# Attention and two MLPs on one core: the bias inside the score matmuls, value products in two groups a pair

## The diff under test

- The three parts of the cumulative sums are now f32r and go through DRAM into rows 64 to 66 of a copy of K (`kcum`); rows 0 to 63 of it are a copy of the high part of K by DMA. The matmul with the low part of Q takes `kcum`, and the low part of Q has ones in the added rows. The selector, its table and its matmul go.
- The mask is f32r, and one matmul adds it for both heads of a unit.
- `VALUES_AFTER`: the value products of units 0 and 1 come after unit 3, those of units 2 to 5 after unit 6. `values_tail`, the last 64 queries' products, comes right behind them, in its own pair.
- Q comes from the host in the padded layout of the tiles; GpSimd prepares it in two instructions and not four. VectorE's first work on the low part of K stands two chunks later.

```diff
@@ -20,9 +20,11 @@
 QT = 4
 TAIL = S - QT * P
 HALF = S // 2
-VOFF = [0, 128, 384, 768, 1280]
-VALL = VOFF[-1] + S
-QW = 2 * 512 + 4 * TAIL
+QMAIN = [0, 512 + 3 * TAIL]
+QTAIL = [512, 512 + TAIL]
+QW = 2 * S + TAIL
+CR = 3
+KR = D + CR
 CHUNK = 1024
 NWA, NWO, NWI, NWG = 8, 4, 4, 4
 RAWS = 2
@@ -51,15 +53,15 @@
 WIDTH = [sum(128 * (t + 1) if t < 4 else S for _, t, _ in u) for u in UNITS]
 POFF = [sum(WIDTH[:u]) for u in range(NU)]
 STAT = [0, 2, 4, 5, 6, 7, 8]
-VALUES_AFTER = {1: (0,), 2: (1,), 4: (2, 3), 6: (4, 5)}
+VALUES_AFTER = {3: (0, 1), 6: (2, 3, 4, 5)}
 NSTAT = 9
 BLOCKS = [sum(min(t, 3) + 1 for _, t, _ in u) for u in UNITS]
 PTOFF = [P * sum(BLOCKS[:u]) for u in range(NU + 1)]
 RT = PTOFF[NU] + P
 PTW = RT + P
-PREP = 5
+PREP = 3
 EARLY = 5
-CUM_STEPS = 12
+CUM_STEPS = 8
 
 TB = 4
 KLO_STEP = 1
...
 
-            kst, qhi, qlo = [], [], []
+            kst, kcum, qhi, qlo = [], [], [], []
             for i in range(2):
                 kst.append(sb(ph, f"kst{i}", [P, 2, S], f32r))
+                kcum.append(sb(ph, f"kcum{i}", [P, 2, S], f32r))
                 qhi.append(sb(ph, f"qhi{i}", [P, QW], f32r))
                 qlo.append(sb(ph, f"qlo{i}", [P, QW], f32r))
-            qraw = sb(ph, "qraw", [P, 2, S])
+            qraw = sb(ph, "qraw", [P, QW])
             kraw = [sb(ph, f"kraw{i}", [P, 2, S]) for i in range(2)]
             vv = [sb(ph, f"vv{i}", [P, 2, QT + 1, D]) for i in range(2)]
             with ExitStack() as pr:
                 sp = sb(pr, "sp", [32, S])
                 zer = sb(pr, "zer", [32, S])
                 cum = sb(pr, "cum", [32, S])
-                cb = sb(pr, "cb", [32, VALL], bf16)
             prob = sb(ph, "prob", [P, POFF[-1] + S + TAIL])
-            sel = sb(ph, "sel", [P, PAIRS * 2 * P], bf16)
-            cum3 = sb(ph, "cum3", [P, VALL], bf16)
-            maskd = sb(ph, "maskd", [P, P], bf16)
-            maskt = sb(ph, "maskt", [P, TAIL], bf16)
+            mraw = sb(ph, "mraw", [P, 3, TAIL])
+            maskd = sb(ph, "maskd", [P, 1, P], f32r)
+            maskt = sb(ph, "maskt", [P, TAIL], f32r)
             nmax = sb(ph, "nmax", [P, NSTAT])
             rsum = sb(ph, "rsum", [P, 2, NSTAT])
             rsume = sb(ph, "rsume", [P, NSTAT])
@@ -140,7 +141,7 @@
             rwide = sb(ph, "rwide", [P, 2 * QT, D])
             rmain = sb(ph, "rmain", [P, QT * P])
             with ExitStack() as pr:
-                rel = sb(pr, "rel", [32, VALL])
+                cparts = sb(pr, "cparts", [32, CR, S], f32r)
             pT = sb(ph, "pT", [P, PTW])
 
         with ExitStack() as ph:
...
@@ -237,11 +239,20 @@
 
             def load_q(p):
                 for dup in range(2):
-                    e.dma_start(qraw[64 * dup:64 * dup + 64, :, :], qT[p]).then_inc(q_loaded, 16)
+                    e.dma_start(qraw[64 * dup:64 * dup + 64, :], qT[p]).then_inc(q_loaded, 16)
 
             def load_k(p, par):
                 for dup in range(2):
                     e.dma_start(kraw[par][64 * dup:64 * dup + 64, :, :], kT[p]).then_inc(k_loaded[par], 16)
+
+            def load_kcum(p, par):
+
+                e.wait_ge(prep_step, PREP * p + 1)
+                e.dma_start(kcum[par][0:D, :, :].bitcast(f32), kst[par][0:D, :, :].bitcast(f32))\
+                    .then_inc(kcum_loaded[par], 16)
+                e.dma_start(kcum[par][D:KR, :, :].bitcast(f32),
+                            cum_dram[bass.ds(2 * p, 2), :, :].rearrange("h c s -> c h s"))\
+                    .then_inc(kcum_loaded[par], 16)
 
             def load_v(p, par):
                 e.dma_start(vv[par][:, :, 0:QT, :], v_main[p]).then_inc(v_loaded[par], 16)
@@ -272,8 +283,13 @@
             load_k(0, 0)
             for c in range(2, FT):
                 load_w0(c)
+                if c == 3:
+                    e.wait_ge(cum_step, CUM_STEPS)
+                    e.dma_start(cum_dram, cparts[:, :, :].bitcast(f32)).then_inc(cum_stored, 16)
             load_k(1, 1)
-            e.wait_ge(pool_step, 12)
+            e.wait_ge(cum_stored, 16)
+            load_kcum(0, 0)
+            e.wait_ge(pool_step, 9)
             load_v(0, 0)
             load_v(1, 1)
             e.dma_start(g_sb[:, :, 0], g).then_inc(g_loaded, 16)
...
@@ -289,6 +305,7 @@
                 if not isinstance(p, int) or p >= 2:
                     e.wait_ge(pv_all, p - 1)
                     load_v(p, par)
+                load_kcum(p + 1, 1 - par)
 
             for p in range(NWA):
                 load_pair(p, p % 2)
...
             for par in range(2):
-                step(e.memset(qhi[par][:, 1024 + TAIL:1024 + 2 * TAIL].bitcast(f32), 0.0))
-                step(e.memset(qlo[par][:, 1024 + TAIL:1024 + 2 * TAIL].bitcast(f32), 0.0))
+                step(e.memset(qlo[par][:, 0:QTAIL[1]].bitcast(f32), 1.0))
+                step(e.memset(qlo[par][:, QTAIL[1]:QTAIL[1] + TAIL].bitcast(f32), 0.0))
+                step(e.memset(qlo[par][:, QTAIL[1] + TAIL:QW].bitcast(f32), 1.0))
             settle()
             step(e.affine_select(out=ident[:, :], in_=ident[:, :], compare_op=ALU.not_equal, fill=1.0,
                                  base=0, pattern=[[-1, P]], channel_multiplier=1))
-            step(e.affine_select(out=identb[:, :], in_=identb[:, :], compare_op=ALU.not_equal, fill=1.0,
-                                 base=0, pattern=[[-1, P]], channel_multiplier=1))
-
-            step(e.affine_select(out=maskd[:, :], in_=maskd[:, :], compare_op=ALU.is_ge, fill=MASKED,
+            mdiag = mraw[:, 0:2, :].rearrange("p c n -> p (c n)")
+            step(e.affine_select(out=mdiag, in_=mdiag, compare_op=ALU.is_ge, fill=MASKED,
                                  base=0, pattern=[[-1, P]], channel_multiplier=1))
             for c in range(2):
                 settle()
-                step(e.affine_select(out=maskt[64 * c:64 * c + 64, :], in_=maskt[64 * c:64 * c + 64, :],
+                step(e.affine_select(out=mraw[64 * c:64 * c + 64, 2, :], in_=mraw[64 * c:64 * c + 64, 2, :],
                                      compare_op=ALU.is_ge, fill=MASKED, base=0, pattern=[[-1, TAIL]],
                                      channel_multiplier=1))
             settle()
 
             def ones(n):
-                return one[:, :, :].broadcast_to([P, 2, n])
+                return one[:, 0, :].broadcast_to([P, n])
+
+            step(e.tensor_tensor(identr[:, :], ident[:, :], ones(P), ALU.mult))
+            step(e.tensor_tensor(maskd[:, 0, :], mdiag, ones(P), ALU.mult))
+            e.tensor_tensor(maskt[:, :], mraw[:, 2, :], ones(TAIL), ALU.mult).then_inc(consts_ready, 1)
 
             def prep(p, par, i):
 
@@ -367,29 +384,12 @@
                                 ALU.mult).then_inc(prep_step, 1)
                 e.wait_ge(q_loaded, 32 * (p + 1))
                 q, l = qhi[par], qlo[par]
-                main = lambda x: x[:, 0:1024].rearrange("p (c n) -> p c n", c=2)
-                tail = lambda x: x[:, 1024:QW].rearrange("p (c n) -> p c n", c=2)[:, :, 0:TAIL]
-                rm, rt = qraw[:, :, 0:512], qraw[:, :, 512:S]
-                e.tensor_tensor(main(q), rm, ones(512), ALU.mult).then_inc(prep_step, 1)
-                e.tensor_tensor(tail(q), rt, ones(TAIL), ALU.mult).then_inc(prep_step, 1)
-                e.wait_ge(prep_step, count + 3)
-                e.tensor_tensor(main(l), rm, main(q).bitcast(f32), ALU.subtract).then_inc(prep_step, 1)
-                e.tensor_tensor(tail(l), rt, tail(q).bitcast(f32), ALU.subtract).then_inc(prep_step, 1)
+                e.tensor_tensor(q[:, :], qraw[:, :], ones(QW), ALU.mult).then_inc(prep_step, 1)
+                e.wait_ge(prep_step, count + 2)
+                e.tensor_tensor(l[0:D, :], qraw[0:D, :], q[0:D, :].bitcast(f32), ALU.subtract)\
+                    .then_inc(prep_step, 1)
 
             prep(0, 0, 0)
-
-            step(e.memset(sel[:, :], 0.0))
-            settle()
-            for part in range(3):
-                ins = (e.affine_select(out=sel[:, :].rearrange("p (h n) -> p h n", n=P),
-                                     in_=sel[:, :].rearrange("p (h n) -> p h n", n=P),
-                                     compare_op=ALU.not_equal, fill=1.0, base=-32 * part,
-                                     pattern=[[-1, 2 * PAIRS], [0, P]], channel_multiplier=1))
-                if part < 2:
-                    step(ins)
-                    settle()
-                else:
-                    ins.then_inc(consts_ready, 1)
 
             def split_w(n):
 
...
@@ -483,8 +483,9 @@
             w0_chunk(FT - 1, 1, True)
 
 
-            def scores(p, par, u):
+            def scores(p, par, i, u):
                 if u == 0:
+                    e.wait_ge(kcum_loaded[par], 32 * (i + 1))
                     e.wait_ge(prep_step, PREP * (p + 1))
                     e.wait_ge(klo_ready, p + 1)
 
@@ -496,32 +497,28 @@
                     e.wait_ge(exp_done[u - 4], p + 1)
                 else:
                     e.wait_ge(exp_done[3], p + 1)
```

(93 more changed lines are left out.)

## The program it belongs to

```python
# q, k, v: (4, 8, 576, 64), s: (4, 8, 576)
scores = q @ k.transpose(0, 1, 3, 2) / np.sqrt(64)
cum = np.cumsum(np.maximum(s, 0.0), axis=-1)
bias = -(cum[:, :, :, None] - cum[:, :, None, :])
scores = np.where(causal, -1000000000.0, scores + np.minimum(bias, 0.0))
attn = softmax(scores)                        # each sum + 1e-9
x = (attn @ v), as (2304, 512)
h = (x @ w1) * (x @ w2) @ w3                  # w1, w2: 512 x 1024, w3: 1024 x 1024
x = h @ w_out1                                # 1024 x 512
h = x @ w_in                                  # 512 x 1024
solu = h * softmax(h)
out = layernorm(solu) * g_ln @ w_out2         # 1024 x 512
```

## Baseline

| | |
|---|---|
| median of 3 (lowest, highest) | 806.59 us (804.94, 809.1) |
| the profiled execution: its time, its span | 810.8 us, 809.0 us |
| granted TensorE clock, mean of the span | 0.985 of full speed |
| TensorE busy, share of the span | 778.7 us, 96% |
| VectorE busy | 421.3 us, 52% |
| ScalarE busy | 271.1 us, 34% |
| GpSimd busy | 230.2 us, 28% |
| DMA, mean over the span | 59 GB/s |

### Its profile

The page is one execution under the profiler, slowest core; times in us unless marked ns, Lnnn a source line. Parts: engine busy times, 40 slices in busy tenths (PEclk is TensorE's granted clock), DMA queues, the critical chain, the costliest instruction groups (busy, mean ns, idle before and its releaser), DMA issues.

```text
span 809.0 us, 13289 instructions
## 1 busy us (share of the span) xinstructions
PE 778.7 (96%) x5078; PEld 685.5 (85%) x5094; DVE 421.3 (52%) x660; ACT 271.1 (34%) x604; POOL 230.2 (28%) x163
## 2 busy tenths in 40 slices
PE   7399989999999999999999999999899999999998
PEld 6278767787778799999999999999778888888886
DVE  4975677777776624122121211302786566566553
ACT  3014635555556532122131221312322232323222
POOL 5904887886646008100000000000760000000000
PEclk9689999999999999999999999999999999999999
DMA  7148545553443204100000000000100000000001
GB/s 218 40 155 248 148 129 147 151 143 102 117 102 88 68 1 156 53 1 1 0 0 0 0 0 0 0 1 1 46 7 14 26 18 21 26 26 13 26 26 40
DMA packets 23640, 47.61 MB, mean 59 GB/s; under 512 B 4640, under 2 KB 12832, under 8 KB 23488
## 3 DMA queue, kind: packets, MB, share of 16 engines
q1 hardware_dynamic: 23472, 45.18, 19.3%
q10 hardware_dynamic: 144, 2.10, 0.7%
HBM read 40.45 MB, written 6.82 MB: 58 GB/s over the span
## 4 chain that ended last, share of the span: by engine, by line
PE 90%; DVE 6%; DMA 2%; issue 1%; ACT 1%; SPq 0%; another core or an unknown queue 0%; ACTq 0%; DVEq 0%
PE ps L616 25%; PE ps L730 12%; PE ps L705 12%; PE ps L676 11%; PE ps L541 6%; PE ps L573 5%; PE ps L470 4%; PE ps L505 3%; PE ps L506 2%; PE ps L714 2%; PE ps L510 2%; DVE wb_lo L1094 1%; DVE rel L959 1%; PE ps L586 1%; PE ps L508 1%
## 5 line engine op out<-in xcount | busy, mean ns | idle before, releaser
L616 PE MATMUL ps<-x_hi,wa_hi 128*128 128x384 f32 x384 | 128.8, 335 | 0.2 <-issue 0.2
L616 PE MATMUL ps<-x_hi,wa_lo 128*128 128x384 f32 x384 | 128.3, 334 | 0.0
L616 PE MATMUL ps<-x_lo,wa_hi 128*128 128x384 f32 x384 | 128.3, 334 | 0.0
L1042 DVE TENSOR_TENSOR ab<-a_sb,ps 128x384 f32<-128x384 f32 x48 | 26.6, 554 | 187.8 <-ACT a_sb L818 187.8
L791 ACT ACTIVATE prob<-ps,nmax 128x128 f32<-128x128 f32 (+2 forms) x144 | 79.5, 557 | 90.8 <-DVE nmax L1008 90.8
L410 POOL TENSOR_TENSOR wb_hi<-raw,one 128x1024 fp32r<-128x1024 f32 x4 | 9.3, 2326 | 242.5 <-PE ps L616 242.2
L1008 DVE TENSOR_REDUCE nmax<-ps 128x1 f32<-128x384 f32 (+4 forms) x112 | 69.2, 618 | 16.7 <-PE ps L510 9.3
L616 PEld LDWEIGHTS ps<-x_hi,wa_hi 128*128 128x128 f32 x384 | 72.1, 188 | 0.5 <-issue 0.4
L616 PEld LDWEIGHTS ps<-x_lo,wa_hi 128*128 128x128 f32 x384 | 72.1, 188 | 0.0
L616 PEld LDWEIGHTS ps<-x_hi,wa_lo 128*128 128x128 f32 x384 | 72.1, 188 | 0.0
L818 ACT ACTIVATE a_sb<-ps 128x384 f32<-128x384 f32 x48 | 23.6, 492 | 129.3 <-PE ps L616 129.3
(11 more groups left out here) (136 smaller groups left out, 1710.9 us busy)
## 6 DMA issues: line engine op xcount, KB each, us to landing
qraw<-qT SPq DMA_DIRECT2D x32, 288.0 KB, 4.2
kraw<-kT SPq DMA_DIRECT2D x32, 288.0 KB, 4.4
out<-osb SPq DMA_DIRECT2D x18, 256.0 KB, 2.0
vv<-v_main SPq DMA_DIRECT2D x16, 256.0 KB, 4.1
raw<-w SPq DMA_DIRECT2D x8, 512.0 KB, 4.6
w_raw<-w3T SPq DMA_DIRECT2D x7, 512.0 KB, 3.4
w_raw<-w_out SPq DMA_DIRECT2D x8, 256.0 KB, 4.4
w3o<-w3o_sb ACTq DMA_DIRECT2D x1, 2048.0 KB, 9.0
```

The source lines that it names most:

```text
L616: mm = e.matmul(o, x[:, f, ws], y[:, k, :], start=(k == 0 and t == 0), stop=(k == KT - 1 and t == 2))
L1042: e.tensor_tensor(ab[:, f % 2, :], a_sb[:, f % 2, :], ps[:, 2 * (f % 2) + 1, 0:NT], ALU.mult)\
```

## A guess before measuring

TensorE was taken to set the pace of the attention pairs. From 806.6 us, 26 us (16 pairs at 1.6) and 12 us at the start came off, MLPs unchanged: about 769 us, 8 in 10 between 755 and 789.

## Measured

Change in run time: +1.6%.

| | before | after |
|---|---|---|
| median; lowest to highest of four | 807.72 us; 804.94 to 809.1 | 831.31 us; 817.17 to 842.31 |
| ratio to before, 95% interval | | 1.0158 (1.0102 to 1.0214) |
| span of the profiled execution | 809.0 us | 838.4 us |
| mean granted clock of that span | 0.985 | 0.947 |
| first scores begin | 72.4 us | 55.0 us |

The change is slower. Executions of the changed kernel fall into two kinds, 817 to 822 us with a mean granted clock of 0.975 to 0.979 and 840 to 842 us with 0.945 to 0.947; the ratio is that of the first kind, and the profile is one of the second. The three stages of the table add up: -17.4 + 46.8 + 0.0 = 29.4 us, the difference of the spans. The setup won more than forecast, the pairs lost, the MLPs did not move.

What follows compares the result with a forecast made beforehand.

Steps and rivals of the forecast that it cites:

- The setup: Start of the kernel: selector table and VectorE's cumulative tiles go, three short conversions come; about 12 us saved.
- the pairs: 16 attention pairs of 13.14 us: 1.95 us saved in each on paper, 1.6 expected to arrive, 26 us in all.
- the MLPs: The MLP stage: its time was to stay as it was.
- What bounds a pair: Attention pairs: TensorE, busy all the time, sets the pace of 13.14 us where the change acts.
- gaps that move: Attention pairs: VectorE's 9.5 us of work must fit into shifting gaps; 1.6 of 1.95 us expected to arrive.
- the folded bias: Attention pairs, TensorE: no selector matmul, cumulative sums carried by the copy of K, f32r mask; 1.05 us a pair saved.
- the regrouping: Attention pairs, TensorE: value products in two groups a pair and not five; three groups fewer save 0.9 us.
- the selector's columns: Attention pairs, TensorE: the selector streams 3136 columns a pair, so dropping it saves 1.31 us.
- the mask in f32r: Attention pairs, TensorE: a short f32r weight load hides less well than bf16; 0.25 us a pair given back, an estimate.
- entering a group: Value products, TensorE: entering seems to cost about as much as the 0.15 us a group found fixed in the chain.
- GpSimd: Attention pairs that split MLP weights: GpSimd keeps its preparation and needs about 11.5 us a pair.
- The way to slower that the prediction named: Every pair: K copy lands late, TensorE waits some 4 us, pairs take 15 us, total near 825; slower overall 0.06.

## Looking back

### Why the prediction was wrong

Forecast were 769 us; the median was 831.3 us and the ratio to the kernel before 1.0158, slower by either. **The main cause: in 12 of the 16 pairs VectorE's addition of 1e-9 to nine row sums begins 0.22 us after GpSimd's copy of Q and waits until that instruction ends (2.02 us for an instruction of 0.17); TensorE idles 2.3 us behind it, and its granted clock then falls from 2.4 to 1.2 GHz for part of most of these pairs.** With the addition moved to ScalarE and nothing else changed, the kernel took 780.4 us, a ratio of 0.9663 to the kernel before.

Point by point:

- **What bounds a pair.** The prediction read that TensorE was busy all the time and VectorE 9.5 us in 13.14, allowed 0.35 us for "gaps that move", and treated the other engines as capacities. That step failed: those gaps cost a pair 1.45 us more than the whole change saved, before any loss of clock (14.59 us for 13.14). A busy share says nothing of when a short instruction falls beside a long one of another engine. The kernel before had been near the edge: its additions took 0.52 us at the median and 1.70 at most, in a pair in which one began 0.22 us behind the copy of Q, where the instruction alone takes 0.17.
- **Neither half of the change does it.** With the folded bias alone, with its setup, the addition came 0.2 to 0.3 us before the copy of Q in the later pairs and 0.04 us before the scaling of K in the earlier ones (780.1 us); with the regrouping alone 0.00 to 0.10 us before the copy of Q (805.5 us). With both, the last unit's scores end 0.6 us before VectorE's low part of K does, where with one half alone they end together with it or later. GpSimd's scaling of K follows the scores at once, but VectorE's row maximum must wait for the low part, so the addition that hangs on it comes 2.61 us behind the start of the scaling of K and not 1.8 to 2.1, and 0.22 us behind the copy of Q. A 0.4 us memset on GpSimd ahead of the copy of Q took the changed kernel's median from 831 to 789.5 us; a 0.2 us reciprocal ahead of the addition took the kernel with the regrouping alone from 805.5 to 824.2 us. With the copy of Q cut in halves the addition waited 1.00 us instead of 2.02 and the kernel took 800.8 us. So it is the order of two starts, and the length of the one instruction that came first.
- **The clock.** The prediction had no term for it. With the wait but at full clock a pair takes 14.6 us; with the clock at half for 6.8 us of it 17.07. Matmuls of zeros in the two gaps kept the clock at 1.00 and the pairs at 14.59 us, 812.6 to 816.3 us in all where the changed kernel took 817 to 842. So of the 3.9 us that a pair lost in the profile of 838.4 us, 1.45 are the wait less the work saved, and 2.5 the clock that the wait brings down; in the trace of the 820.57 us execution the clock's part is 0.7.
- **The folded bias** was put at 1.05 us a pair. Alone it brought 0.75: from 13.14 to 12.39. Which of the estimate's parts (the selector's columns, the mask in f32r) was too high was not separated.
- **The regrouping** was put at 0.9 us a pair, three groups fewer at 0.3 each. Alone it brought 0.30. It also brought a wait that was not there before, TensorE on ScalarE's copy of the transposed probabilities, 4.5 us in 16 times or 0.28 us a pair; without it the three groups would have given about 0.6, an estimate from these two numbers. That entering a group costs as much as leaving it was a guess, and nothing here measured it.
- **GpSimd** was put at 11.5 us in the pairs that split weights, under TensorE. With the wait gone it was busy 52.37 of 53 us and those pairs took 12.52 us against 12.08 for the later ones: it needs 12.5, since its instructions wait for VectorE's too (the first of the split, 1.89 us in the changed kernel, took 3.00 beside VectorE's low part of K). With that instruction on ScalarE the same pairs took 12.1.
- **The setup** was put at 12 us and brought 17.4 in the profile, 14 to 17 over the traces. The mechanism was right: with GpSimd's selector table built again, though unread, the scores began at 73.1 us instead of 55.0, and VectorE's conversions of 0.45 us took 4 to 6.5.
- **The way to slower that the prediction named,** a late copy of K by DMA, did not occur. The waits before score matmuls, 4.4 us together, end 0.10 us behind VectorE's low part of K in every pair of the loop, so they are VectorE's; the longest, 2.3 us, came when that instruction took 3.50 us instead of 1.36 beside GpSimd's work, and once, with the weight split on ScalarE, it took 5.53 and TensorE waited 4.4.

Without the wait the forecast would have been 11 us too low (780.4 for 769), inside its range; the direction was lost with the wait alone. Part of that would have been luck: the pairs would have won 0.6 to 1.1 us each instead of 1.6, and the setup made up for some of it.

The wait is what the Trainium skill, page "SBUF — State Buffer", section "Who interferes with whom", describes: VectorE's `tensor_scalar` and copies from SBUF can take the port pair shared with GpSimd, whoever comes first holds it for the whole instruction, and the other is fully blocked. The trace agrees: 2.02 us against 0.17, ending with GpSimd's instruction, and 1.00 us when that one was halved; the reciprocal, which the section does not list among the ops that grab the pair, took 0.22 us beside the same copy. Read beside the additions of 0.52 and 1.70 us in the kernel before, the rule would have put the risk into the forecast.

On the clock, the same skill's "TensorE: Matmul & The Clock Gate", section "What's actually happening", says that the gate follows how busy the engine has been. The trace agrees: 1.00 until after the gap of 1.8 us, then 0.50, and 1.00 over four pairs once the gap was filled.

### What to carry to other kernels

When a change moves engines against each other, look in the profile for short VectorE instructions whose duration varies between executions (0.17 to 1.7 us here for 128x9) and see which GpSimd instruction they end with; that spread is a warning in the kernel before, whatever the busy shares say. Put such an instruction on ScalarE, or keep GpSimd's instructions short, rather than rely on who starts first. And price a gap on TensorE not by its length alone: 2.3 us of waiting in a pair cost another 0.7 to 2.5 us in clock, and useless matmuls in the gap took 17 us off the median here. Where the profile names no releaser for a wait, look in the timeline for the instruction that ended just before it: here it was VectorE's low part of K, 0.10 us before, every time.

### What the hardware showed that was not expected

- A delay of 0.2 us on one engine decides 19 us (805.5 to 824.2), and 0.4 us of added work on another takes 42 us off the median (831.3 to 789.5): VectorE's addition and GpSimd's copy exclude each other for a whole instruction.
- The changed kernel's clock repeats from pair to pair: in the profile at 0.50 for 6.8 us of every 17.07, in another execution of the same kernel for 3.4 us in some pairs (15.0 to 15.8 us) and not in others (14.6), which gives 840 and 821 us for the same program.
- In the setup, VectorE's instruction of 0.45 us took 6.5 us beside GpSimd's low part of Q and the memset behind it, the longest such wait in these traces.
